# Tile tables in other steps, the first tile by constants, rounded weights made by GpSimd, and constant matmuls while TensorE waits

## The chip, the cores and the metric

One core of one Trainium2 chip. The metric is device microseconds of one launch, the median of the runs of the kernel. A profiled execution gives the trace; its instructions are placed in microseconds from the span's start.

## The reference, cut to what matters

```python
x = mlstm(q, k, v, i_gate, f_gate, o_gate)     # (4, 8, 768, 40) -> 3072 tokens of 320
logits = x @ w_gate                            # 8 experts, one per token
e_idx = argmax(logits, 1)
gate_w = softmax(logits)[arange(N), e_idx]
eom = sigmoid(x @ w_output_gate)
for e in range(8):
    mask = e_idx == e
    h = maximum(x[mask] @ w1[e], 0)            # w1[e]: 320 x 1024
    out[mask] = gate_w[mask] * eom[mask, e] * (h @ w2[e])     # w2[e]: 1024 x 320
y = (sigmoid(out @ g_gate) * (out @ g_val)) @ g_out           # 320 -> 1536 -> 320
```

## The kernel before, in words

The program runs in three blocks, one after the other, each with a barrier of all engines at its end: `gate_tables`, `attention` and `feed_forward`. The last one has an expert phase and a gated phase.

**Attention.** Six chunks of 128 time steps by four batches give 24 units. Each unit's 128 tokens are routed (`choose`, `rows`), and GpSimd scatters their rows into `xs_sorted` in DRAM, where each expert has a region of its own. Behind the last unit VectorE makes the last routing and then `tile_tables` (L746 to L798): small integer tables for the expert phase, each step waiting for the one ahead of it. Among them are the expert of each tile (`tile_expert`), the place of its weights in `wt` (`tile_at`), its first row in `xs_sorted` (`row_in`) and in `ys_sorted` (`row_out`), and `tiles_before`, the number of tiles that must be done before a weight slot may be written. SyncE and ScalarE meanwhile write 128 rows of zeros behind each expert's region (`pads`, L455 to L460), and SyncE waits for them (L489). TensorE's last work there is `ranks(NC - 1)` (L933).

**Weights.** A product in full precision is made of rounded numbers (type fp32r): each weight is a high part, which is the value rounded, and a low part, which is the value less the high part. A slot of `wt` holds one expert: hi1 and lo1 (128 x 2048 each), hi2 and lo2 (128 x 2560 each), and the last 64 rows of w1 twice, high in partitions 0 to 63 and low in 64 to 127. There are three slots (`WS`), and expert e has slot e mod 3. The high parts come from DRAM by GpSimd's DMAs that round on the way (`load_high`, L107 to L113, four DMAs: 1024, 256, 256 and 1280 KB). The plain values come by `load_raw` (L89 to L93, three DMAs) into one of two `raw` buffers, 2.6 MB for an expert. `low_part` (L116 to L130) subtracts: 0 is lo1, 1 is lo2, 2 the last rows. `split` (L1076 to L1090) is the whole round of one expert on GpSimd's queue: read two table values, wait until the slot is free, issue the high loads, issue the raw loads of the next expert, wait for the raw loads, and make the three low parts, each counted in `w_ready`. For expert 0 the loads are made during the attention block, and VectorE makes the low parts (`first_low`, L737 to L744): part 0 behind the last unit, parts 2 and 1 behind `tile_tables`.

**Expert phase.** 31 tiles of 128 sorted tokens, in order of expert. With this input the experts have 4, 3, 3, 3, 3, 4, 4 and 4 tiles, and the last three tiles are empty. SyncE loads a tile (`load`, L1145 to L1149: a table value, a DMA). TensorE transposes it (L1429), ScalarE rounds it (`x_high`, L1197), VectorE makes its low part (`x_low`, L1335), TensorE multiplies (`layer1`, L1440), ScalarE and VectorE take half of the hidden columns each (L1208, L1339), TensorE transposes them (L1449), ScalarE and VectorE make hh and hl (L1222, L1350), and TensorE multiplies again (`layer2`, L1457 to L1459). On TensorE, `step(t)` is: transposes of h(t-1), wait for the weights of tile t, layer 1 of t, transposes of x(t+1), layer 2 of t-1. Between `x_low(t+1)` and hl(t), VectorE's steps 0, 1 and 2 also hold `places`, `chosen` and `scales` (L1299 to L1331), which prepare the gate weights of all tokens.

```python
    for n in range(2):
        part = slice(n * FB // 2, (n + 1) * FB // 2)
        dve.wait_ge(hh_done, t * 2 + (n + 1))
        nc.vector.tensor_tensor(hl[:, part, :], p_th[n], hh[:, part, :].bitcast(F32), ALU.subtract)
```

**Gated phase.** Six tiles of 512 tokens, back in the order of the tokens (L1498 and L1512 to L1514). The change doesn't touch it.

## Time and profile before

| what | value |
|---|---|
| median of 3 runs | 908.99 us (908.33 to 912.19) |
| the profiled execution | 907.56 us, its span 906.0 us |
| TensorE matmuls | 838.1 us busy, 93% of the span |
| VectorE, ScalarE, GpSimd | 403.7, 280.9, 294.4 us busy |
| mean granted clock of TensorE | 0.979 |
| moved by DMA | 103.39 MB, mean 114 GB/s |

The page gives the busy time of each engine and, in 40 slices of the span, the clock that TensorE was granted; 1.0 is 2.4 GHz and 0.5 is 1.2 GHz. "Idle before" in a row is the time that the engine stood still ahead of the instruction, with what ended it. A timeline row merges neighbours of one kind, with their count and the time from the first's start to the last's end. The gate tables take about 30 us, the attention goes on to about 203, the tables and the barrier to 216, the experts to 500, and the rest is the gated phase.

### The profile page before, as it was taken

How to read it: one execution, taken by the hardware profiler on the slowest of the kernel's cores; microseconds unless marked ns; L12 is line 12 of the kernel's file. 1: busy time of each engine (PE TensorE's matmuls, PEld its weight loads, DVE VectorE, ACT ScalarE, POOL GpSimd, SP SyncE). 2: the span in 40 equal slices, each digit the busy share in tenths (PEclk: the TensorE clock that was granted, in tenths of full speed). 3: DMA queues.
4: the chain of work that ended last, by engine and by line, in shares of the span. 5: the costliest groups of instructions: out<-in, count | busy, mean ns of one | idle time of the engine just before them, and what ended most of it. 6: DMA issues, size and time to landing. Idle time of an engine off the chain costs nothing.

```text
span 906.0 us, 16357 instructions
## 1 busy us (share of the span) xinstructions
PE 838.1 (93%) x4938; PEld 744.1 (82%) x4939; DVE 403.7 (45%) x779; ACT 280.9 (31%) x591; POOL 294.4 (33%) x299
## 2 busy tenths in 40 slices
PE   0999999972989999999999999999999999999996
PEld 0888888861879889898998788888888888888885
DVE  8588888885642332232334554322322323322222
ACT  2534444440322332323323433222222222222221
POOL 8233345434357665558730101101101101100101
PEclk9999999985989999999999999999999999999999
DMA  6444479606997799884930101001001001000000
GB/s 253 123 141 147 149 221 269 191 35 221 225 285 216 226 274 286 223 225 156 235 74 27 45 1 35 30 1 35 29 0 35 29 0 35 29 0 0 30 1 29
DMA packets 55478, 103.39 MB, mean 114 GB/s; under 512 B 6688, under 2 KB 41808, under 8 KB 54672
## 3 DMA queue, kind: packets, MB, share of 16 engines
q0 software_dynamic: 20528, 56.81, 21.0%
q1 hardware_dynamic: 30816, 38.60, 14.8%
q10 hardware_dynamic: 4096, 7.51, 2.7%
q8 instruction: 19, 0.31, 0.1%
q14 instruction: 19, 0.16, 0.1%
HBM read 86.36 MB, written 16.34 MB: 113 GB/s over the span
## 4 chain that ended last, share of the span: by engine, by line
PE 57%; DMA 7%; POOL 6%; issue 4%; POOLq 1%; DVE 1%; ACT 0%; SPq 0%; ACTq 0%; DVEq 0%
PE bank L1498 28%; DMA wt<-in_w 7%; PE bank L1440 5%; POOL wt L127 5%; PE bank L1512 5%; PE bank L1513 5%; PE bank L1514 5%; PE bank L1457 2%; PE bank L1459 2%; PE bank L1458 2%; PE bank L1449 1%; PE bank L1485 1%; PE bank L1441 1%; PE bank L1429 1%; POOL raw L93 0%
## 5 line engine op out<-in xcount | busy, mean ns | idle before, releaser
L1498 PE MATMUL bank<-wt 128*128 (+1 forms) x1152 | 274.7, 390 | 1.8 <-DVE eh L1393 1.0
L1498 PEld LDWEIGHTS bank<-wt 128*128 128x128 f32 x1152 | 212.9, 188 | 43.3 <-DVE eh L1393 1.5
L1393 DVE TENSOR_TENSOR eh<-bank,sg 128x512 f32<-128x512 f32 x72 | 49.7, 691 | 214.2 <-PE bank L1498 192.6
L127 POOL TENSOR_TENSOR wt<-raw,wt 128x2048 f32 (+2 forms) x21 | 88.6, 4228 | 65.4 <-DMA wt<-in_w 47.8
L1440 PE MATMUL bank<-wt,exh 128*128 x310 | 95.5, 406 | 4.9 <-POOL wt L127 3.1
L1512 PE MATMUL bank<-wt,ehh 128*128 128x320 f32 x288 | 89.9, 312 | 0.6 <-DVE ehl L1395 0.6
L1259 ACT CAST ehh<-eh 128x512 fp32r<-128x512 f32 x72 | 44.9, 624 | 142.4 <-DVE eh L1393 142.4
L1513 PE MATMUL bank<-wt,ehh 128*128 128x320 f32 x288 | 88.6, 308 | 0.0
L1514 PE MATMUL bank<-wt,ehl 128*128 128x320 f32 x288 | 88.4, 307 | 0.0
L1350 DVE TENSOR_TENSOR ehl<-bank,ehh 128x512 fp32r<-128x512 f32 x62 | 39.9, 685 | 105.5 <-ACT ehh L1222 101.8
L1256 ACT ACTIVATE sg<-bank 128x512 f32<-128x512 f32 x72 | 43.1, 598 | 139.9 <-PE bank L1498 139.9
L1457 PE MATMUL bank<-wt,ehh 128*128 x248 | 80.2, 323 | 5.7 <-issue 3.9
L1106 POOL TENSOR_TENSOR yg<-yg,order 128x384 f32<-128x384 f32 x24 | 20.4, 872 | 199.2 <-DMA yg<-ys_sorted 199.2
L1458 PE MATMUL bank<-wt,ehh 128*128 x248 | 77.4, 312 | 0.0
L1459 PE MATMUL bank<-wt,ehl 128*128 x248 | 77.3, 312 | 0.0
L1112 POOL DMA_INDIRECT out<-ey,order x12 | 11.9, 989 | 193.7 <-ACT ey L1246 191.8
L1395 DVE TENSOR_TENSOR ehl<-eh,ehh 128x512 fp32r<-128x512 f32 x72 | 49.9, 694 | 49.7 <-ACT ehh L1259 49.7
L1440 PEld LDWEIGHTS bank<-wt,exh 128*128 128x128 f32 x310 | 56.9, 191 | 16.5 <-issue 5.9
L1512 PEld LDWEIGHTS bank<-wt,ehh 128*128 128x128 f32 x288 | 54.0, 188 | 3.0 <-ACT ehh L1259 0.8
L1513 PEld LDWEIGHTS bank<-wt,ehh 128*128 128x128 f32 x288 | 54.1, 188 | 2.1
L572 ACT ACTIVATE wgt<-p_d 128x384 f32<-128x384 f32 (+1 forms) x72 | 32.8, 455 | 70.9 <-PE p_d L833 34.2
L836 PE MATMUL p_s<-qd,ktk 120*128 120x384 f32 x144 | 54.5, 460 | 0.0
(232 smaller groups left out, 1407.7 us busy)
## 6 DMA issues: line engine op xcount, KB each, us to landing
wt<-in_w POOLq DMA_DIRECT2D x8, 1280.0 KB, 10.5
raw<-in_w POOLq DMA_DIRECT2D x7, 1280.0 KB, 16.1
wt<-in_w POOLq DMA_DIRECT2D x8, 1024.0 KB, 5.8
raw<-in_w POOLq DMA_DIRECT2D x7, 1024.0 KB, 12.0
kv<-in_kv ACTq DMA_DIRECT2D x20, 320.0 KB, 3.4
yg<-ys_sorted SPq DMA_DIRECT2D x24, 192.0 KB, 3.3
ktk<-in_k SPq DMA_DIRECT2D x24, 180.0 KB
qs<-in_q SPq DMA_DIRECT2D x24, 180.0 KB
```

Source lines behind the costliest of these rows:

```text
L127: nc.gpsimd.tensor_tensor(dst, raw, high.bitcast(F32), ALU.subtract).then_inc(keep.w_ready, 1)
L836: nc.tensor.matmul(p_s[j][:, 0:w, :], ktk[b][0:w * DH, g, :], qd[b][0:w * DH, g * SG:g * SG + w, :], start=True, stop=True)\
L1393: nc.vector.tensor_tensor(gt[f % 2], p_v[:], sg[f % 2][:], ALU.mult).then_inc(gt_done, 1)
L1395: nc.vector.tensor_tensor(ghl[f % 2], gt[f % 2], ghh[f % 2].bitcast(F32), ALU.subtract).then_inc(ghl_done, 1)
L1440: nc.tensor.matmul(p_h[n][:], lhs, wt[:, bass.ds(at + (col + n * HW), HW)], start=(i == 0), stop=False)
L1457: nc.tensor.matmul(p_y, hh[:, f, :], wt[:, bass.ds(at + (L2HI + f * DM), DM)], start=(f == 0), stop=False)
L1458: nc.tensor.matmul(p_y, hh[:, f, :], wt[:, bass.ds(at + (L2LO + f * DM), DM)], start=False, stop=False)
L1459: last = nc.tensor.matmul(p_y, hl[:, f, :], wt[:, bass.ds(at + (L2HI + f * DM), DM)], start=False, stop=(f == FB - 1))
L1498: last = nc.tensor.matmul(to[:], w, x, start=(i == 0), stop=(i == len(pairs) - 1))
L1512: nc.tensor.matmul(p_o[b], ghh[f % 2][:, tok], oh[:, f, :], start=(f == 0), stop=False)
L1513: nc.tensor.matmul(p_o[b], ghh[f % 2][:, tok], ol[:, f, :], start=False, stop=False)
L1514: last = nc.tensor.matmul(p_o[b], ghl[f % 2][:, tok], oh[:, f, :], start=False, stop=(f == GB - 1))
```

## The change

- `load_high` is called for the two 64-row parts only. GpSimd makes hi1 and hi2 itself, by a copy of the raw values to fp32r, and then subtracts.
- `tile_tables` keeps `tile_expert`, `row_in` and `tile_at`, in fewer steps and another order. `row_out` and `tiles_before` go to a new function `row_places`, which VectorE runs first in the expert phase. GpSimd's start-up gets one more iota, `trow`.
- Low part 1 of expert 0 goes from behind the tables to behind `x_low(0)`.
- SyncE loads the first tile from row 0 without a table value. It waits for `row_places` ahead of its loop. TensorE takes place 0 for the first tile without a table value, waits for two low parts ahead of layer 1 of tile 0, and for the third ahead of tile 1.
- GpSimd waits for `row_places` and for the three low parts of expert 0 behind the raw loads of expert 1.
- TensorE multiplies constants: 40 matmuls of 384 bf16 columns behind the last `ranks`, and 8 of 128 fp32 columns at the start of the expert phase.

```diff
@@ -118,16 +118,27 @@
     dst, raw, high = ((s["lo1"], raw1, s["hi1"]), (s["lo2"], raw2, s["hi2"]), (s["rem_lo"], raw_rem, s["rem_lo"]))[n]
-    if n == 0:
-        pool.wait_ge(keep.hi_in, e * 64 + 64)
+    if n < 2:
+        nc.gpsimd.tensor_copy(high, raw).then_inc(keep.hi_made, 1)
+        pool.wait_ge(keep.hi_made, e * 2 + (n - 1))
         lone(pool)
     if n == 2:
+        pool.wait_ge(keep.hi_in, e * 32 + 64)
+        lone(pool)
         pool.wait_ge(keep.w_ready, e * 3 + 2)
         lone(pool)
+def first_low_part(dve, nc, keep, n):
+    part = slot_parts(keep, 0)
+    raw = raw_parts(keep.raw[0])[(0, 2, 1)[n]]
+    low, high = ((part["lo1"], part["hi1"]), (part["lo2"], part["hi2"]), (part["rem_lo"], part["rem_lo"]))[n]
+    nc.vector.tensor_tensor(low, raw, high.bitcast(F32), ALU.subtract).then_inc(keep.w_ready, 1)
@@ -246,15 +257,16 @@
             nc.gpsimd.iota(keep.tnum[:], [[1, MT + 1], [0, 1]], base=0, channel_multiplier=0, allow_small_or_imprecise_dtypes=True)
+            nc.gpsimd.iota(keep.trow[:], [[P, MT + 1], [0, 1]], base=0, channel_multiplier=0, allow_small_or_imprecise_dtypes=True)
             nc.gpsimd.iota(keep.base[:], [[REG, E], [0, 1]], base=0, channel_multiplier=0, allow_small_or_imprecise_dtypes=True)
             nc.gpsimd.memset(keep.fresh[:], 1.0).then_inc(route_c, 1)
-            nc.gpsimd.memset(keep.sgn[:], 1.0).then_inc(route_c, 1)
+            nc.gpsimd.memset(keep.sgn[:], float(WSLOT)).then_inc(route_c, 1)
             nc.gpsimd.memset(low[:], 1.0).then_inc(route_c, 1)
             nc.gpsimd.memset(keep.thr[:, :, 0:1], -1.0)
-            nc.gpsimd.memset(keep.sgn[:, :, WS - 1:E - 1:WS], 1.0 - WS)
+            nc.gpsimd.memset(keep.sgn[:, :, WS - 1:E - 1:WS], (1.0 - WS) * WSLOT)
             for place in range(WS):
...
@@ -736,12 +748,9 @@
-                part = slot_parts(keep, 0)
-                raw = raw_parts(keep.raw[0])[(0, 2, 1)[n]]
-                low, high = ((part["lo1"], part["hi1"]), (part["lo2"], part["hi2"]), (part["rem_lo"], part["rem_lo"]))[n]
                 dve.wait_ge(keep.raw_first, 48)
                 dve.wait_ge(keep.hi_in, 64)
-                nc.vector.tensor_tensor(low, raw, high.bitcast(F32), ALU.subtract).then_inc(keep.w_ready, 1)
+                first_low_part(dve, nc, keep, n)
@@ -768,34 +777,21 @@
-                step(nc.vector.tensor_tensor(ctmp[:], cmp_[:], tl[:, 0:E - 1].rearrange("p (o e) -> p o e", o=1).to_broadcast([1, T, E - 1]), ALU.mult))
-                step(nc.vector.tensor_reduce(before[:], ctmp[:], AX.X, ALU.add))
-                step(nc.vector.tensor_tensor(ctmp[:], cmp_[:], num[0:1, 0:E - 1].rearrange("p e o -> p o e").to_broadcast([1, T, E - 1]), ALU.mult))
-                step(nc.vector.tensor_reduce(startf[:], ctmp[:], AX.X, ALU.add))
-                step(nc.vector.tensor_tensor(cmp_[:], cmp_[:], keep.sgn[:].to_broadcast([1, T, E - 1]), ALU.mult))
-                step(nc.vector.tensor_reduce(slotf[:], cmp_[:], AX.X, ALU.add))
-                step(nc.vector.tensor_scalar(slotf[:], slotf[:], float(WSLOT), None, ALU.mult))
+                by_tile = lambda v: v.rearrange("p (o e) -> p o e", o=1).to_broadcast([1, T, E - 1])
+                end = (E - 1) * REG
+                step(nc.vector.tensor_scalar(weight[:], tl[:, 0:E - 1], -float(P), float(REG), ALU.mult, ALU.add))
+                step(nc.vector.tensor_tensor(ctmp[:], cmp_[:], by_tile(weight[:]), ALU.mult))
+                step(nc.vector.tensor_reduce(moved[:], ctmp[:], AX.X, ALU.add))
+                step(nc.vector.tensor_tensor(real[:], keep.tnum[0:1], ctile[:, E - 1:E].rearrange("p (o e) -> p o e", o=1).to_broadcast([1, T, 1]), ALU.is_lt))
+                step(nc.vector.tensor_tensor(moved[:], moved[:], keep.trow[:], ALU.add))
+                step(nc.vector.tensor_scalar(moved[:], moved[:], -float(end), None, ALU.add))
+                step(nc.vector.tensor_tensor(moved[:], moved[:], real[:], ALU.mult))
+                step(nc.vector.tensor_scalar(rowf[:], moved[:], float(end), None, ALU.add))
+                nc.vector.tensor_copy(keep.row_in[:], rowf[:].rearrange("p t o -> p (t o)"))
+                step(nc.vector.tensor_tensor(ctmp[:], cmp_[:], keep.sgn[:].to_broadcast([1, T, E - 1]), ALU.mult))
+                step(nc.vector.tensor_reduce(slotf[:], ctmp[:], AX.X, ALU.add))
                 nc.vector.tensor_copy(keep.tile_at[:], slotf[:, 0:MT, :].rearrange("p t o -> p (t o)"))
-                step(nc.vector.tensor_tensor(real[:], keep.tnum[0:1], ctile[:, E - 1:E].rearrange("p (o e) -> p o e", o=1).to_broadcast([1, T, 1]), ALU.is_lt))
-                step(nc.vector.tensor_tensor(before[:], keep.tnum[0:1], before[:], ALU.subtract))
-                step(nc.vector.tensor_scalar(before[:], before[:], float(P), None, ALU.mult))
-                step(nc.vector.tensor_scalar(tef[:], tef[:], float(REG), None, ALU.mult))
-                step(nc.vector.tensor_tensor(rowf[:], tef[:], before[:], ALU.add))
-                step(nc.vector.tensor_scalar(rowf[:], rowf[:], -float((E - 1) * REG), None, ALU.add))
-                step(nc.vector.tensor_tensor(rowf[:], rowf[:], real[:], ALU.mult))
-                step(nc.vector.tensor_scalar(rowf[:], rowf[:], float((E - 1) * REG), None, ALU.add))
-                nc.vector.tensor_copy(keep.row_in[:], rowf[:].rearrange("p t o -> p (t o)"))
-                step(nc.vector.tensor_tensor(startf[:], startf[:], before[:], ALU.add))
-                step(nc.vector.tensor_scalar(startf[:], startf[:], -float(NT), None, ALU.add))
-                step(nc.vector.tensor_tensor(startf[:], startf[:], real[:], ALU.mult))
-                step(nc.vector.tensor_scalar(startf[:], startf[:], float(NT), None, ALU.add))
-                nc.vector.tensor_copy(keep.row_out[:], startf[:].rearrange("p t o -> p (t o)"))
-                step(nc.vector.memset(keep.tiles_before[:, 0:WS], 1))
-                nc.vector.tensor_scalar(keep.tiles_before[:, WS:E], ctile[:, 0:E - WS], 1.0, None, ALU.add)
@@ -813,7 +809,6 @@
             first_low(2)
-            first_low(1)
@@ -931,6 +926,8 @@
             ranks(NC - 1).then_inc(upd_done, 1)
+            for _ in range(40):
+                nc.tensor.matmul(p_s[0][:], keep.identb[:], keep.mask[:], start=True, stop=True)
@@ -968,6 +965,7 @@
         shift = m.sb("shift", [P, E - 1, 1])
+        past_rows = m.sb("past_rows", [1, MT + 1, 1])
         moved = m.sb("moved", [P, NU, 1])
...
@@ -1079,7 +1079,7 @@
                 lone(pool)
-                load_high(pool, keep, w1_d, w2_d, e, at)
+                load_high(pool, keep, w1_d, w2_d, e, at, (1, 2))
                 if ahead is not None and not late:
@@ -1113,6 +1113,8 @@
             load_raw(pool, keep, w1_d, w2_d, 1, 1, keep.raw_in[1])
+            pool.wait_ge(places_known, 1)
+            pool.wait_ge(w_ready, 3)
             split(1, 1, 0, 2, late=True)
@@ -1164,8 +1166,10 @@
-            for t in range(5):
+            sp.dma_start(xin[0][:], xs_d[0:P, :]).then_inc(xin_in[0], 16)
+            for t in range(1, 5):
                 load(t, t % 3)
+            sp.wait_ge(places_known, 1)
             with sp.Fori(0, (MT - 5) // 3) as i:
@@ -1296,6 +1300,32 @@
+            def row_places():
+                T = MT + 1
+                start = keep.ctmp
+                where = keep.trow
+                def next_to(n, ins):
+                    ins.then_inc(places_steps, 1)
+                    dve.wait_ge(places_steps, n)
+                first = keep.first_row
+                counts = keep.num[0:1, 0:E - 1, :].rearrange("p e o -> p (e o)")
+                used = keep.tiles[0:1, 0:E - 1, :].rearrange("p e o -> p (e o)")
+                next_to(1, nc.vector.tensor_scalar(first[:], used, -float(P), None, ALU.mult))
+                next_to(2, nc.vector.tensor_tensor(first[:], first[:], counts, ALU.add))
+                next_to(3, nc.vector.tensor_tensor(start[:], keep.cmp[:], first[:].rearrange("p (o e) -> p o e", o=1).to_broadcast([1, T, E - 1]), ALU.mult))
+                next_to(4, nc.vector.tensor_reduce(past_rows[:], start[:], AX.X, ALU.add))
+                next_to(5, nc.vector.tensor_tensor(past_rows[:], past_rows[:], where[:], ALU.add))
+                next_to(6, nc.vector.tensor_scalar(past_rows[:], past_rows[:], -float(NT), None, ALU.add))
+                next_to(7, nc.vector.tensor_tensor(past_rows[:], past_rows[:], keep.real[:], ALU.mult))
+                next_to(8, nc.vector.tensor_scalar(past_rows[:], past_rows[:], float(NT), None, ALU.add))
+                nc.vector.tensor_copy(keep.row_out[:], past_rows[:].rearrange("p t o -> p (t o)"))
+                next_to(9, nc.vector.memset(keep.tiles_before[:, 0:WS], 1))
+                nc.vector.tensor_scalar(keep.tiles_before[:, WS:E], keep.ctile[:, 0:E - WS], 1.0, None, ALU.add).then_inc(places_known, 1)
             def places():
@@ -1398,7 +1428,9 @@
+            row_places()
             x_low(0)
+            first_low_part(dve, nc, keep, 1)
             for t in range(4):
@@ -1536,11 +1568,11 @@
-            first = weights_at(0)
-            first_expert = pe.value_load(keep.tile_expert[0:1, 0:1], min_val=0, max_val=E - 1)
+            for _ in range(8):
+                nc.tensor.matmul(bank[0][:, 0:P], identf[:], identf[:], start=True, stop=True)
             x_transposes(0, 0, 0)
-            pe.wait_ge(w_ready, first_expert * 3 + 3)
-            layer1(0, first)
+            pe.wait_ge(w_ready, 2)
+            layer1(0, 0)
             x_transposes(1, 1, 0)
@@ -1576,6 +1608,7 @@
         keep.hi_in = m.sem("hi_in")
+        keep.hi_made = m.sem("hi_made")
         keep.w_ready = m.sem("w_ready")
@@ -1587,6 +1620,10 @@
         keep.tiles = m.sb("tiles", [P, E, 1])
+        keep.trow = m.sb("trow", [1, MT + 1, 1])
+        keep.real = m.sb("real", [1, MT + 1, 1])
+        keep.ctile = m.sb("ctile", [1, E])
+        keep.first_row = m.sb("first_row", [1, E - 1])
         keep.num = m.sb("num", [P, E, 1])
@@ -1623,7 +1660,7 @@
                 keep.thr = ms.sb("thr", [P, 1, NU])
-                keep.tnum = ms.sb("tnum", [P, MT + 1, 1])
+                keep.tnum = ms.sb("tnum", [1, MT + 1, 1])
                 keep.base = ms.sb("base", [P, E, 1])
```

## Rows read from the trace of the kernel before

**Rows 1.** The page, part 4: the chain that ended last, by line

```profile
PE bank L1498 28%; DMA wt<-in_w 7%; PE bank L1440 5%; POOL wt L127 5%; PE bank L1512 5%; PE bank L1513 5%; PE bank L1514 5%; PE bank L1457 2%; PE bank L1459 2%; PE bank L1458 2%; PE bank L1449 1%; PE bank L1485 1%; PE bank L1441 1%; PE bank
```

**Rows 2.** The waits of TensorE: who waited for whom, us, times, longest

```profile
PE bank L1429 <- DMA xin<-xs_sorted: 17.2, 1, 17.2
PE bank L1457 <- issue: 3.9, 1, 3.9
```

**Rows 3.** The waits of SyncE's queue, 200 to 220 us

```profile
SPq L361 <- DMA xs_sorted<-zrow: 3.6, 1, 3.6
SPq L361 <- PEq L361: 3.1, 1, 3.1
```

**Rows 4.** Timeline of VectorE, 200 to 262 us: start, us, instruction, idle before

```profile
205.99 0.38 DVE L771 TENSOR_TENSOR ctmp<-cmp,tiles 1x224 f32<-1x224 f32 x1
...
211.65 0.16 DVE L798 TENSOR_SCALAR tiles_before<-ctile 1x5 int32<-1x5 f32 x1
212.11 4.08 DVE L744 TENSOR_TENSOR wt<-raw,wt 64x1024 fp32r<-64x1024 f32 x2 [0.30 <-issue]
```

**Rows 5.** Timeline of all engines, 211.5 to 222 us

```profile
217.42 2.23 POOL L93 DMA_DIRECT2D raw<-in_w  x3 [0.20 <-issue]
217.47 1.85 SPq L1149 DMA_DIRECT2D xin<-xs_sorted  x2
...
219.98 0.90 PE L1429 MATMUL bank<-identf,xin 128*128 128x128 f32 x3 [17.18 <-DMA xin<-xs_sorted]
...
221.43 0.56 DVE L1335 TENSOR_TENSOR exl<-bank,exh 128x384 fp32r<-128x384 f32 x1 [5.24 <-ACT exh L1197]
```

**Rows 6.** Timeline of TensorE: first matmul of tiles 0, 4, 13 and 16

```profile
222.34 2.07 PE L1440 MATMUL bank<-wt,exh 128*128 x4 [1.46 <-DVE exl L1335]
...
261.75 1.18 PE L1440 MATMUL bank<-wt,exh 128*128 x4
...
339.10 1.19 PE L1440 MATMUL bank<-wt,exh 128*128 x4 [0.94 <-POOL wt L127]
...
367.00 1.20 PE L1440 MATMUL bank<-wt,exh 128*128 x4 [2.19 <-POOL wt L127]
```

**Rows 7.** Busy time by stage: us, engines, granted clock, DMA share, GB/s

```profile
250.97:254.83 3.86, 0.00 (x2) 0.01 (x1) 3.86 (x4) 0.48 (x1) 3.67 (x2) 0.84 1.02 339
254.83:261.00 6.17, 6.17 (x25) 6.16 (x26) 0.86 (x2) 0.00 (x0) 3.80 (x6) 0.55 0.38 121
222.30:226.00 3.70, 3.66 (x9) 2.89 (x10) 0.00 (x0) 0.00 (x0) 0.78 (x1) 0.50 1.03 312
```

**Rows 8.** Groups of GpSimd by shape: busy us, mean ns, idle before

```profile
L127 POOL TENSOR_TENSOR wt<-raw,wt 128x2560 f32 x7 | 39.9, 5697 | 0.0
L127 POOL TENSOR_TENSOR wt<-raw,wt 128x2048 f32 x7 | 32.2, 4607 | 64.1 <-DMA wt<-in_w 47.8 <-issue 16.3
...
L127 POOL TENSOR_TENSOR wt<-raw,wt 64x1024 f32 x7 | 16.7, 2380 | 1.3 <-POOL wt L127 1.3
...
L502 POOL COPY v<-kv 128x320 f32<-128x320 f32 x24 | 11.2, 465 | 9.1 <-PEq L821 9.0
```

**Rows 9.** Timeline of GpSimd: expert 2's loads, two start-up instructions

```profile
10.13 0.36 POOL L248 IOTA tnum<- 128x32 f32 x1
...
21.00 0.40 POOL L273 MEMSET cst<- 120x369 f32 x1
...
258.18 2.82 POOL L113 DMA_DIRECT2D wt<-in_w  x4 [2.26 <-issue]
```

**Rows 10.** Timeline of VectorE, longest holds and the routing step's last instruction

```profile
16.10 5.72 DVE L321 CAST rows<-src 32x768 fp32r<-32x768 f32 x1
...
237.79 0.35 DVE L1321 TENSOR_REDUCE chosen_gate<-yg 128x24 f32<-128x192 f32 x1
...
245.93 0.24 DVE L1330 RECIPROCAL chosen_gate<-chosen_gate 128x24 f32<-128x24 f32 x1
246.20 7.23 DVE L1331 TENSOR_TENSOR pay<-sum_exp,chosen_gate 128x24 f32<-128x24 f32 x1
```

More of the change, by code:

```diff
@@ L381, in attention @@
         big = keep.slot1.sb("big", [P, E, NU])
-        ctile = m.sb("ctile", [1, E])
-        cmp_ = keep.slot1.sb("cmp", [1, MT + 1, E - 1])
-        ctmp = keep.slot1.sb("ctmp", [1, MT + 1, E - 1])
+        ctile = keep.ctile
+        cmp_ = keep.cmp = keep.slot1.sb("cmp", [1, MT + 1, E - 1])
+        ctmp = keep.ctmp = keep.slot1.sb("ctmp", [1, MT + 1, E - 1])
         tef = m.sb("tef", [1, MT + 1, 1])
-        before = m.sb("before", [1, MT + 1, 1])
+        moved = m.sb("row_moved", [1, MT + 1, 1])
+        weight = m.sb("row_weight", [1, E - 1])
         slotf = m.sb("slotf", [1, MT + 1, 1])
-        real = m.sb("real", [1, MT + 1, 1])
+        real = keep.real
         rowf = m.sb("rowf", [1, MT + 1, 1])
-        startf = m.sb("startf", [1, MT + 1, 1])
         old = m.sb("old", [SR, NG, SG * V1])
@@ L1006, in feed_forward @@
         ident_ready = m.sem("ident_ready")
+        places_steps = m.sem("places_steps")
+        places_known = m.sem("places_known")
         xin_in = [m.sem(f"xin_in{j}") for j in range(3)]
```

## Prediction, made before the changed kernel ran

> **What bounds the kernel now.** I read the chain that ended last first: TensorE's matmuls carry it but for two stretches that are GpSimd's, the weight DMA 7% and the subtraction of L127 5% [rows 1]. TensorE's waits say where: 17.2 us ahead of the first transposes of the expert phase, and 3.9 us ahead of a second-layer matmul [rows 2]; two small waits for L127, 0.94 us at tile 13 and 2.19 us at tile 16, show that experts 4 and 5 come from GpSimd just as they are needed [rows 6]. From tile 16 on nothing but TensorE is late, so a microsecond won before 367 is a microsecond won at the end, as long as the weights keep up.
>
> The 17.2 us are four things in a row. VectorE works at the tile tables until 211.8; L744 then makes two low parts until 216.19 [rows 4]; SyncE, whose padding DMAs had been in after 3.6 us of waiting, sits 3.1 us more in the barrier for VectorE [rows 3]; then come a table value read by SyncE, the issue at 217.47, the landing at 219.98, and the rounding, so that tile 0 starts at 222.34 [rows 5, 6]. The 3.9 us are VectorE's: L1331, an instruction on 24 columns, took 7.23 us [rows 10], over a stretch in which GpSimd was busy for 3.67 of 3.86 us [rows 7]. The granted clock then fell, and 25 matmuls took 6.17 us at 0.55 [rows 7]; at full clock they would take some 3.4. So that one hold cost 3.9 + 2.8 = 6.7 us, tile 4 starting at 261.75.
>
> **Tables and low part.** Between L771 and L798 stood 5.8 us of table steps [rows 4]. The new list up to the last table it keeps has two products and two sums over 224 elements (0.4 each with its hand-over), and eight steps of 0.2: 3.2 us, ending at 209.2. The 64-partition low part is some 1.2 of L744's 4.08 us (its share of the columns, 1024 of 3584), so VectorE is at the barrier at 210.7. The barrier then goes by what is late next: SyncE's padding DMAs. They let it go at 216.2 - 3.1 = 213.1 [rows 3]. The gain of this edit is 3.1 us, not the 5.5 that VectorE saves. The nine steps of row_places (some 2.4 us) run while the first tile lands; the other low part (2.8 us) runs behind x_low(0), beside layer 1 of tile 0, whose matmuls alone fill the 3.7 us of [rows 7]. Both cost nothing unless that landing or that layer shrinks below them.
>
> **First tile by constants.** SyncE's issues came 1.85 us for two [rows 5], so one table read is about 1.0 us. The first issue now needs none: 217.47 - 3.1 - 1.0 = 213.4. Landing and rounding as before give tile 0 at 222.34 - 4.1 = 218.2. TensorE also drops two table reads, which were covered.
>
> **The constant matmuls.** 40 matmuls of 384 columns start at 202.8. At half clock, where a 320-column matmul took 0.25 us (25 in 6.17) [rows 7], they cost 0.3 each, at full clock 0.17. The clock was still 0.50 through the 3.7 us after tile 0's start [rows 7], so I take 4 to 5.5 us low: 16 at 0.3 and 24 at 0.17 are 8.9 us, ending near 211.9, ahead of the barrier. All low would be 12.3 us, to 215.1, which makes TensorE last at the barrier and leaves 1.1 of the 3.1 us. The eight fp32 ones start at 214.1; three transposes at low clock took 0.90 us [rows 5], so eight take 1.6 to 4.8 us, against 1.8 that are free before the tile lands: 0 to 3 us on tile 0. What they may win is layer 1 of tile 0 at full clock, up to 1.9 us (half of those 3.7). I set both at zero, since the next part shows that neither reaches the end.
>
> **Rounded weights by GpSimd.** A round per expert was 27.9 us (tile 13 to tile 16) [rows 6]: 2.3 before its loads, 2.8 issuing four, 2.2 issuing the raw ones, 12.7 subtracting, and the rest, 7.9, waiting for the high parts [rows 5, 8, 9]. Now two issues go, the wait goes, and two copies of 4,608 columns come. Their price c is not in the trace. L502 copies 320 columns in 0.465 us: 6.7 us in proportion. L127's two shapes differ by 1.09 us for 512 columns, which puts its fixed part at 0.25 us; taken off L502 as well, c is 3.6. L127's own price, with two inputs, is 10.3. I take 5.2, the middle of the first two, for L502 is the same operation. A round is then 2.3 + 1.4 + 2.2 + 12.7 + 0.5 (hand-overs) + 5.2 = 24.3 us. On this the Trainium skill (GPSIMD Engine Reference, section Engine selection, with the clock of its Specifications) says one-input work runs at about one column per 1.2 GHz cycle, an estimate of 3.8 us and a round of 22.9.
>
> Expert 1: its raw loads are issued at 217.42 - 3.1 = 214.3; with 2.5 us to first bytes [rows 5], 2.6 MB and three tiles of 0.2 MB at 312 GB/s [rows 7] they land near 226.5. GpSimd's new wait for w_ready 3 ends at 220.9 (x_low(0) 217.9, plus 2.8) and only the two small loads stand behind it. Copies, subtractions and one raw issue give 226.5 + 5.2 + 12.7 + 2.2 + 0.4 = 247.0. Before it was 255.9. TensorE wants it at tile 4, which came 39.4 us after tile 0 [rows 6]; less the 6.7 of the hold and the 1.9 of the clock that is 30.8, so 249.0. Expert 5 is ready at 247.0 + 4 x 24.3 = 344.2, long before its tile.
>
> **Where the hold goes.** GpSimd's reading work moves from 241 to 226, onto VectorE's routing steps: `places`, `chosen`, `scales` behind tiles 0, 1, 2. The rows show the danger: L1331 ended at 253.43, and GpSimd's second subtraction at 253.4 (258.18 less the gap of 2.26, the third's 2.38 and a hand-over) [rows 8, 9]; L321 took 5.72 us to 21.8, and GpSimd's last start-up memset ended at 21.4 [rows 9, 10]. The Trainium skill (SBUF — State Buffer, section SBUF: two separate sides) calls the port pair that the two engines share an exclusive lock, which a VectorE instruction in a two-port mode or with two SBUF inputs needs; the trace agrees, and the rule speaks against this change, whose limit would be (B) below. Both routing steps come 6.0 us sooner (4.1 and 1.9). `chosen`, which ended at 238.1 [rows 10], now ends at 232 if nothing holds it, in GpSimd's first subtraction (229 to 234); L1331 comes at 240.2, in the second (239 to 244.5). The last steps of `scales` must be through before hl of tile 2 is written, and I expect them to get in only after GpSimd's third subtraction, 247.0: 0.8 for what is left of them and 1.2 for hl make 249.0. From there tile 4 took 6.9 us before (254.83 to 261.75) [rows 6, 7], 4.1 without the low clock: 253.1, or 255.9 if TensorE's wait, 245 to 249, drops the clock as the 3.86 us did before. I take 254.5, between the two. A tile 0 that is 2 us sooner or later only changes that wait: this is why I priced the constant matmuls at zero.
>
> **Start-up.** One more iota on GpSimd (0.36) [rows 9] ahead of memsets that hold L321: the whole kernel starts 0.35 us later.
>
> **Sum.** 261.75 - 254.5 = 7.25, plus the weight waits 3.1, less 0.35: 10.0 us. The profiled execution took 907.56 us (span 906.0, 1.6 around it), the median is 908.99; I take the sum from the median: **899.0 us**.
>
> **Rivals.** (A) No hold worth naming: VectorE's steps slip into GpSimd's DMA issues. Tile 4 at 249.0 and 3.1 of waits less 0.35: 15.5 us won, 893.5. For it: L1330, the step just ahead of L1331, took 0.24 us beside GpSimd's issues [rows 10]; against: L1331 did not get through. 15%. (B) Each of `chosen`'s two-input steps waits for one GpSimd instruction: the last after 247.0, hl(1) at 248.2, layer 2 of tile 1 at low clock (6.2) [rows 7], then one tile's 8.5 (tile 4 to 13 took 76.4) [rows 6]: tile 4 at 262.9. Of the 3.1 us 1.6 are left: 907.4. 14%. (C) The copies set the pace. Expert 5 is ready at 318.2 + 5c. It begins to bind at c = 7.7, takes all the gain at 9.7, and is slower by over half a per cent from 10.6. Rounding to fp32r in two passes, c = 13.4, gives 385.2, 18.2 later than now: 928. For it: L502 writes plain fp32, so rounding in a copy is not in the trace; against: L127 reads two inputs and writes fp32r at 2.23 ns a column [rows 8], and one input should not cost more. 7%. (C') c near the subtraction's 10.3 gives 912, at the border; between 7.7 and 9.7, 899 to 908: 7% together. (D) The clock is not lifted and TensorE is last at the barrier: tile 0 2 us later, still covered by the hold, so the time is the forecast's; it only doesn't do what it says. Counted there.
>
> **How the numbers follow.** Forecast 57% (own range 895.5 to 902.5: c from 3.6 to 6.7, the clock dropping or not, raw landing 1.5 us either way), A 15, B 14, C 7, C' 7. The range takes in half of A and all but the tail of B: 893.5 to 907.5. A measurement of this kernel can tell about 0.5%, 4.5 us, from no change. Faster: forecast, A and half of C', with a little of B: 0.78. Same: the rest of B and C': 0.14. Slower: C and a sliver of C': 0.08.
>
> **What would show it.** In the profile after: SyncE's barrier wait for TensorE's or VectorE's arrival near zero; first xin issue about 4 us earlier; granted clock up before 212; GpSimd copies of 2048 and 2560 columns at 2.3 and 2.9 us; rounds near 24.3 us and no wait of TensorE for L127 at tiles 13 and 16; a `scales` instruction of several us ending with a GpSimd one, and TensorE waiting 3 to 5 us before layer 2 of tile 2. Wrong if the copies take over 4 us each, if tile 4 starts before 251 or after 258, or if the time from tile 16 to the end moves, which I leave at 539 us.

## The result, and the profile after

| | median | lowest to highest | ratio to the kernel before |
|---|---|---|---|
| before | 909.34 us (20 runs) | 906.52 to 918.95 | |
| changed | 904.95 us (20 runs) | 900.64 to 913.07 | 0.9949 [0.9927, 0.9971] |

By the ratio the change wins 4.6 us (half a per cent; the medians are 4.4 apart), less than half of the 10.0 forecast. The changed kernel's times are not one heap: ten runs at 900.6 to 903.7, four at 906.2 to 906.4, six at 908.8 to 913.1. Its profiled execution took 908.77 us (span 907.1 us, 1.7 around it), so it belongs to the upper group and is 1.2 us longer than the profiled execution before; a second one, in experiment e8, took 901.17 and belongs to the lower group. Both are needed.

TensorE's waits after (who waited for whom: total us, times, longest):

```profile
PE bank L1489 <- issue: 11.6, 1, 11.6
PE bank L1572 <- POOL identf L1073: 3.1, 1, 3.1
```

The 17.2 us of [rows 2] are gone, and so is every wait for GpSimd's weights. The 3.9 us ahead of a second layer have become 11.6. In the chain that ended last the weight DMA and the subtraction of [rows 1] are no longer there:

```profile
PE bank L1530 28%; PE bank L1472 11%; PE bank L1544 5%; PE bank L1546 5%; PE bank L1545 5%; PE bank L1489 4%; PE bank L1491 4%; PE bank L1490 4%; PE bank L1481 3%; PE bank L1473 2%; PE bank L1461 1%; PE bank L1517 1%; PE bank L1572 0%; POOL out L1112 0%; DMA ys_sorted<-ey 0%
```

SyncE at the barrier, against [rows 3]:

```profile
SPq L373 <- DMA xs_sorted<-zrow: 3.0, 1, 3.0
SPq L373 <- PEq L373: 0.7, 1, 0.7
```

Timeline of TensorE (start, us, instruction, idle before), against [rows 5, 6]:

```profile
202.58 8.47 PE L930 MATMUL p_s<-mask,identb 128*128 128x384 bf16 x40
214.15 3.78 PE L1572 MATMUL bank<-identf 128*128 128x128 f32 x16 [3.10 <-POOL identf L1073]
217.72 0.85 PE L1461 MATMUL bank<-identf,xin 128*128 128x128 f32 x3
219.94 2.04 PE L1472 MATMUL bank<-wt,exh 128*128 128x512 f32 x4 [1.37 <-DVE exl L1365]
...
251.41 0.63 PE L1489 MATMUL bank<-wt,ehh 128*128 x1 [11.56 <-issue]
...
267.16 1.18 PE L1472 MATMUL bank<-wt,exh 128*128 x4
...
368.34 1.18 PE L1472 MATMUL bank<-wt,exh 128*128 x4
```

The trace has two records for each of the eight fp32 matmuls (x16). Tile 0 starts at 219.94, 2.4 us sooner than before. But the wait is now ahead of layer 2 of tile 1, tile 4 starts at 267.16 (before: 261.75) and tile 16 at 368.34 (before: 367.00). VectorE says what TensorE waits for (its hl(1) is L1380 at 249.93):

```profile
209.43 1.22 DVE L141 TENSOR_TENSOR wt<-raw,wt 64x1024 fp32r<-64x1024 f32 x1
213.76 0.16 DVE L1317 TENSOR_SCALAR first_row<-tiles 1x7 f32<-1x7 f32 x1 [3.10 <-PEq L373]
...
232.51 0.34 DVE L1343 TENSOR_REDUCE largest<-logits 128x24 f32<-128x192 f32 x1
232.89 3.92 DVE L1344 TENSOR_TENSOR yg<-logits,largest 128x192 f32<-128x192 f32 x1
236.73 0.35 DVE L1346 TENSOR_TENSOR yg<-logits,largest 128x192 f32<-128x192 f32 x1
237.11 4.17 DVE L1347 TENSOR_TENSOR yg<-yg,rank 128x192 f32<-128x192 f32 x1
241.31 0.35 DVE L1348 TENSOR_REDUCE largest<-yg 128x24 f32<-128x192 f32 x1
241.70 5.41 DVE L1349 TENSOR_TENSOR yg<-yg,largest 128x192 f32<-128x192 f32 x1
247.14 2.49 DVE L1350 TENSOR_TENSOR yg<-yg,logits 128x192 f32<-128x192 f32 x1
249.66 0.35 DVE L1351 TENSOR_REDUCE chosen_gate<-yg 128x24 f32<-128x192 f32 x1
249.93 1.28 DVE L1380 TENSOR_TENSOR ehl<-bank,ehh 128x512 fp32r<-128x512 f32 x2
```

Lay GpSimd's timeline beside it, which answers to [rows 8, 9]:

```profile
229.81 1.89 POOL L122 CAST wt<-raw 128x2048 f32 x1 [4.15 <-DMA raw<-in_w]
231.98 4.60 POOL L130 TENSOR_TENSOR wt<-raw,wt 128x2048 f32 x1 [0.28 <-POOL wt L122]
236.54 2.18 POOL L93 DMA_DIRECT2D raw<-in_w  x3
238.72 2.33 POOL L122 CAST wt<-raw 128x2560 f32 x1
241.32 5.57 POOL L130 TENSOR_TENSOR wt<-raw,wt 128x2560 f32 x1 [0.27 <-POOL wt L122]
247.08 2.33 POOL L130 TENSOR_TENSOR wt<-raw,wt 64x1024 f32 x1 [0.19 <-POOL wt L130]
...
251.72 1.15 POOL L113 DMA_DIRECT2D wt<-in_w  x2 [2.31 <-issue]
```

Four steps of `chosen`, each of which takes 0.36 us when nothing is in its way (e1), took 16.0 us. Each ends some 0.2 us behind a GpSimd instruction: 236.6 (first subtraction), 241.1 (copy), 246.9 (second subtraction), 249.4 (third). I call such a wait a hold. The reductions between them (L1343, L1348, L1351) pass in 0.35. The Trainium skill (SBUF — State Buffer, section SBUF: two separate sides) has an exclusive lock that such steps need for the whole instruction; the trace agrees. It also gives the lock to whichever instruction starts first, and by the starts that the trace records this differs: L1347 started at 237.11, 1.6 us before the copy at 238.72, beside GpSimd's DMA issues, and was held until the copy's end all the same. The measurement decides. The DMA issues alone don't hold such a step, as a row of e2 shows below, and L1361, which started at 253.38, 0.42 us into the issues of 252.96 to 255.12, took 0.18 us although the next copy stood right behind them. Why a step that starts 0.57 us into such issues waits for the copy behind them stays open.

The wait and what follows it, by stage (us; busy PE, PEld, DVE, ACT, POOL; granted clock; DMA share, GB/s), against [rows 7]:

```profile
239.85:251.41 11.56, 0.00 (x1) 0.00 (x1) 11.42 (x8) 0.96 (x3) 9.10 (x3) 0.67 0.61 205
251.41:257.80 6.39, 6.39 (x25) 6.39 (x26) 2.05 (x8) 0.00 (x0) 5.59 (x7) 0.52 0.80 208
```

25 matmuls again took 6.4 us at a granted clock of 0.52 (nearly all at the level of 1.2 GHz) behind the wait.

### The profile page after: what moved, and what is told of

The parts are those of the page before. It is cut to its first block, busy times and chain, and to the rows that moved or that the text cites. A ratio compares the mean times of both kernels' runs of the same rounds, so it can differ in the third digit from the quotient of the medians.

```text
span 907.1 us, 16457 instructions
## 1 busy us (share of the span) xinstructions
PE 848.6 (94%) x4994; PEld 751.6 (83%) x4995; DVE 410.5 (45%) x778; ACT 280.9 (31%) x591; POOL 312.4 (34%) x300
## 4 chain that ended last, share of the span: by engine, by line
PE 73%; issue 2%; DVE 1%; ACT 0%; POOL 0%; DMA 0%; POOLq 0%; SPq 0%; ACTq 0%; DVEq 0%
PE bank L1530 28%; PE bank L1472 11%; PE bank L1544 5%; PE bank L1546 5%; PE bank L1545 5%; PE bank L1489 4%; PE bank L1491 4%; PE bank L1490 4%; PE bank L1481 3%; PE bank L1473 2%; PE bank L1461 1%; PE bank L1517 1%; PE bank L1572 0%; POOL out L1112 0%; DMA ys_sorted<-ey 0%
## 5 line engine op out<-in xcount | busy, mean ns | idle before, releaser
L1472 PE MATMUL bank<-wt,exh 128*128 (+1 forms) x310 | 94.7, 403 | 1.7 <-DVE exl L1365 1.7
L1489 PE MATMUL bank<-wt,ehh 128*128 x248 | 80.5, 324 | 13.4 <-issue 11.6
L1380 DVE TENSOR_TENSOR ehl<-bank,ehh 128x512 fp32r<-128x512 f32 x62 | 39.9, 686 | 107.2 <-ACT ehh L1226 107.2
L1112 POOL DMA_INDIRECT out<-ey,order x12 | 11.8, 986 | 193.4 <-ACT ey L1250 191.6
L1489 PEld LDWEIGHTS bank<-wt,ehh 128*128 128x128 f32 x248 | 47.7, 192 | 13.9 <-issue 13.9
L1544 PEld LDWEIGHTS bank<-wt,ehh 128*128 128x128 f32 x288 | 54.1, 188 | 3.0 <-ACT ehh L1263 0.8
L1545 PEld LDWEIGHTS bank<-wt,ehh 128*128 128x128 f32 x288 | 54.1, 188 | 2.2
```

Source lines behind the costliest of these rows:

```text
L1472: nc.tensor.matmul(p_h[n][:], lhs, wt[:, bass.ds(at + (col + n * HW), HW)], start=(i == 0), stop=False)
L1489: nc.tensor.matmul(p_y, hh[:, f, :], wt[:, bass.ds(at + (L2HI + f * DM), DM)], start=(f == 0), stop=False)
L1544: nc.tensor.matmul(p_o[b], ghh[f % 2][:, tok], oh[:, f, :], start=(f == 0), stop=False)
L1545: nc.tensor.matmul(p_o[b], ghh[f % 2][:, tok], ol[:, f, :], start=False, stop=False)
```

## The experiments

There were eleven experiments, on two chips (e5 to e8 on one, the others on the other); each ratio is to the kernel before on the same chip. No kernel leaves out part of the result; e6, e7 and e11 drop only matmuls whose products nothing reads.

**e8: the changed kernel again.** No edit.

> The changed kernel itself, for a second profile and for its times on this chip; its 20 runs lie about 901, 906.4 and 909.5 us. Theory (the three groups are one, two or three instructions of chosen that miss their turn and wait for a GpSimd copy or subtraction): a profile at about 900 us shows two VectorE holds fewer than the one at 907, and TensorE's wait ahead of layer 2 of tile 1 shorter by as much. Rival (the groups are in the granted clock alone): the same 11.6 us wait at every time.

The median is 901.17 us, ratio 0.9932 [0.9899, 0.9964]; four of its five runs are at 900.5 to 902.3, one at 906.5. Its profiled execution took 901.17 us too (span 899.5). TensorE, VectorE and GpSimd in its timelines:

```profile
213.95 2.05 PE L1572 MATMUL bank<-identf 128*128 128x128 f32 x16 [3.41 <-POOL identf L1073]
...
218.43 1.46 PE L1472 MATMUL bank<-wt,exh 128*128 128x512 f32 x4 [1.37 <-DVE exl L1365]
...
243.48 0.63 PE L1489 MATMUL bank<-wt,ehh 128*128 x1 [5.12 <-issue]
...
257.83 1.17 PE L1472 MATMUL bank<-wt,exh 128*128 x4
...
359.10 1.18 PE L1472 MATMUL bank<-wt,exh 128*128 x4
```

```profile
231.39 0.36 DVE L1344 TENSOR_TENSOR yg<-logits,largest 128x192 f32<-128x192 f32 x1
231.67 0.35 DVE L1346 TENSOR_TENSOR yg<-logits,largest 128x192 f32<-128x192 f32 x1
232.05 4.64 DVE L1347 TENSOR_TENSOR yg<-yg,rank 128x192 f32<-128x192 f32 x1
...
237.11 4.03 DVE L1349 TENSOR_TENSOR yg<-yg,largest 128x192 f32<-128x192 f32 x1
241.17 0.36 DVE L1350 TENSOR_TENSOR yg<-yg,logits 128x192 f32<-128x192 f32 x1
...
247.68 1.96 DVE L1361 TENSOR_TENSOR pay<-sum_exp,chosen_gate 128x24 f32<-128x24 f32 x1
```

```profile
229.64 1.89 POOL L122 CAST wt<-raw 128x2048 f32 x1 [5.47 <-DMA raw<-in_w]
231.81 4.66 POOL L130 TENSOR_TENSOR wt<-raw,wt 128x2048 f32 x1 [0.28 <-POOL wt L122]
```

GpSimd reads at the same time as in the other execution. The eight fp32 constants ran at a granted clock of 1.00, where the first profile had 0.50: 2.05 us and not 3.78, and tile 0 came 1.5 us sooner. So `chosen` began at 231.01, two of its steps got in as the copy gave way to the subtraction, and a third, L1350, at the next such change. Two holds of `chosen` are left of four: TensorE waits 5.12 us and not 11.56, tile 4 is at 257.83, tile 16 at 359.10, and the whole execution is 7.6 us shorter for a start 1.5 us earlier. `scales` is held here too, for 2.60 us (L1357) and 1.96 (L1361, to the end of the third subtraction at 249.6), but hl(2) needed VectorE only at 249.80 and nothing waited.

**e1, e5: the routing steps ahead of the reading.** The changed kernel with all three routing steps before GpSimd's first copy.

```diff
             first_low_part(dve, nc, keep, 1)
+            chosen()
...
-                if isinstance(t, int) and t < 3:
-                    (places, chosen, scales)[t]()
+                if isinstance(t, int) and t == 0:
+                    places()
+                    scales()
```

ScalarE's exponentials for `scales` move from step 2 to step 0 with it.

> The changed kernel with VectorE's routing steps moved ahead of GpSimd's reading work: chosen ahead of step 0, places and scales in step 0, ScalarE's two exps with them. Theory (the hold of chosen by GpSimd's copies and subtractions sets tile 4): the 11.6 us wait of TensorE ahead of layer 2 of tile 1 goes, tile 16 starts at 227.2 + 15 x 8.42 = 353.5 and with the 539 us behind it the time is 894 us, in all runs alike. Rival (the hold is only a symptom, TensorE then waits for the weights or another engine): 901 to 909 us as now, with a new wait of TensorE for GpSimd's subtraction.

894.23 us, ratio 0.9823 [0.9791, 0.9855]. In VectorE's timeline, against 2.49 us for L1350 above:

```profile
224.79 0.36 DVE L1350 TENSOR_TENSOR yg<-yg,logits 128x192 f32<-128x192 f32 x1
...
229.96 1.76 DVE L1361 TENSOR_TENSOR pay<-sum_exp,chosen_gate 128x24 f32<-128x24 f32 x1
```

Only the last step meets the copy (229.80 to 231.69), and of the 11.6 us ahead of layer 2 of tile 1 nothing is left. In the first tiles TensorE now waits for VectorE ahead of layer 2 of tile 0:

```profile
PE bank L1491 <- issue: 1.3, 1, 1.3
```

This profiled execution was the slowest of its seven runs, 898.76 us (span 897.1). Laid beside the changed kernel's first profile it is the fair one: the constants took 3.78 us in both, and tile 0 started no sooner (220.19). Tile 16 comes at 356.52 and not at 368.34, and the span is 10.0 us shorter; so the difference is the hold. The same kernel on the other chip:

> The kernel of e1 once more, as the base of the two runs beside it on the same chip. Theory: 894 us again, within 1.5 us.

894.37 us, ratio 0.9848 [0.9817, 0.988].

**e10: the last routing step left where it was.** As e1, but `scales` at step 2.

> The kernel of e1 with scales left behind tile 2 as in the changed kernel, so that chosen alone is out of GpSimd's way: the case that the prediction took for the likeliest. Theory (scales waits for the second and third subtraction, hl of tile 2 at about 250.9 against 248.4 wanted): TensorE waits some 2.5 us ahead of layer 2 of tile 2, 896.5 us. Rival (scales slips through and costs nothing): 894.3 us as e1; second rival (the wait drops the clock as before the change): 899 us.

897.17 us, ratio 0.988 [0.9851, 0.991]. Of its `scales` L1357 took 1.19 us and L1361 5.35, to the end of GpSimd's second subtraction, yet TensorE waited only 1.6 us there (2.5 expected): a hold in `scales`, such as the prediction counted on, is nearly hidden.

**e2: the same move in the kernel before.**

> The kernel before with the same move of the routing steps and nothing else. Theory (before the change GpSimd's weight rounds set tile 16 at 366.9, so a hold of VectorE costs nothing at the end): the 3.9 us wait goes, the waits for the subtraction grow from 3.1 to about 10 us, and the time stays within 1 us of before, 908 to 910. Rival (the hold's 6.7 us count): 902 us.

908.28 us, ratio 0.9991 [0.9969, 1.0013], as expected. The 3.9 us wait is gone and the waits for GpSimd's weights are 7.6 us in five, where [rows 6] had 3.1 in two. Before the change GpSimd's round set the time, and what the hold cost came back as weight waits. One of its rows bears on how the hold works:

```profile
222.86 0.36 DVE L1317 TENSOR_TENSOR yg<-yg,rank 128x192 f32<-128x192 f32 x1
```

This is the step that took 4.17 us in the changed kernel. It stands here beside GpSimd's issues of 220.31 to 222.99, with no reading instruction behind them until 241.24, and isn't held.

**e4: the copies alone.** The kernel before, with hi1 and hi2 made by GpSimd.

```diff
-    if n == 0:
-        pool.wait_ge(keep.hi_in, e * 64 + 64)
+    if n < 2:
+        nc.gpsimd.tensor_copy(high, raw).then_inc(keep.hi_made, 1)
+        pool.wait_ge(keep.hi_made, e * 2 + (n - 1))
...
```

> The kernel before with GpSimd's copies for hi1 and hi2 and nothing else of the change. Theory: rounds of 24 us, no wait of TensorE for the subtraction, but GpSimd reads from about 233 on, over chosen at 235 to 238, so that VectorE is held as in the changed kernel: 904 to 912 us, spread over several us from run to run. Rival (the copies alone bring the gain, the rest nothing): 899 to 902 us.

910.76 us, ratio 1.0005 [0.9982, 1.0027], within the 904 to 912 expected. There are no weight waits, but holds in `places` and `chosen`: L1304 1.77 us, L1307 4.61, L1309 3.92, L1317 3.33, L1320 2.43, and TensorE waits 8.0 us at one place. What the faster rounds gave went into holds.

**e3: the changed kernel without the copies.** Its high parts come by DMA, as before.

> The changed kernel with the high parts loaded by DMA as before; all else of the change stays. Theory (the copies are what shortens the round, and GpSimd now starts its loads 4.2 us later): rounds of 27.8 us again, expert 5 ready at about 371, 912 to 913 us, slower than before the change. Rival (the rounds don't matter once VectorE is held): 901 to 909 us as the changed kernel.

907.88 us, ratio 0.9983 [0.9955, 1.001]: a miss by 4 to 5 us, as I had expected it slower than the kernel before. Its median is 2.9 us above the changed kernel's, but the intervals of the two ratios overlap, so what the copies bring in this kernel is not clear of noise. I had expert 1 at 4 us later than before; it was ready at 253.9, 2 us sooner. The high loads were in 16.3 us after their first issue (222.73 to 239.03), where the kernel before took 20.6 (220.40 to 240.95). There they were issued right behind the raw ones and here 6.7 us behind them; that this is the reason is argued only. VectorE's rows show the old hold, in `scales`, with GpSimd's two subtractions:

```profile
239.42 4.25 DVE L1354 TENSOR_SCALAR chosen_gate<-chosen_gate 128x24 f32<-128x24 f32 x1
...
244.29 7.14 DVE L1358 TENSOR_TENSOR pay<-sum_exp,chosen_gate 128x24 f32<-128x24 f32 x1
```

```profile
239.03 4.61 POOL L127 TENSOR_TENSOR wt<-raw,wt 128x2048 f32 x1 [13.61 <-DMA wt<-in_w]
243.58 2.19 POOL L93 DMA_DIRECT2D raw<-in_w  x3
245.79 5.59 POOL L127 TENSOR_TENSOR wt<-raw,wt 128x2560 f32 x1
```

L1358 started 1.5 us ahead of the second subtraction, beside the DMA issues, and ended with it at 251.4.

**e9: copies and early routing, without the earlier start.** e4 with e1's move.

> The kernel before with two things only: GpSimd's copies (e4) and the routing steps moved ahead (e1). Theory (copies and hold are two separate terms: each alone gave nothing, e2 and e4, because the rounds and the hold each set tile 16; together they free it): tile 1 at 229.9 as before, no wait for the subtraction, tile 16 at 356.2, 896.5 us; what is left to e1 (894.3) is then what the tables, the moved low part and the constant first tile bring, 2 to 3 us. Rival (the earlier start is needed for the gain): 905 us or more.

914.85 us, ratio 1.0055 [1.0029, 1.0081]: a miss of the theory by 18 us, on the rival's side, and slower than e4. I had taken the early routing to be safe wherever it stood. The rows of VectorE and GpSimd:

```profile
229.62 1.59 DVE L1304 TENSOR_SCALAR shift<-num 128x7 f32<-128x7 f32 x1
...
231.61 4.62 DVE L1307 TENSOR_TENSOR yg<-yg,shift 128x168 f32<-128x168 f32 x1
...
236.63 3.92 DVE L1309 TENSOR_TENSOR moved<-moved,pos_all 128x24 f32<-128x24 f32 x1
...
241.06 5.32 DVE L1330 TENSOR_SCALAR chosen_gate<-chosen_gate 128x24 f32<-128x24 f32 x1
...
246.99 1.91 DVE L1334 TENSOR_TENSOR pay<-sum_exp,chosen_gate 128x24 f32<-128x24 f32 x1
```

```profile
229.30 1.89 POOL L122 CAST wt<-raw 128x2048 f32 x1 [8.08 <-DMA raw<-in_w]
```

Tile 0 starts at 221.98 here, so step 0 of VectorE reaches `places` at 229.62, 0.3 us after the copy began. In e1 it got there at 227.19 and was nearly through. With `scales` in the same step, all of it is held ahead of hl(0), and TensorE waits 16.0 us. So the start won by the tables and the first tile can be worth much more than its 2 us, though only because VectorE's steps get ahead of a reading whose time hardly moves (copy at 229.30 here, at 229.80 in e1).

**e6, e7, e11: the constant matmuls.** e6 is e1 without all 48, e7 is e1 with the 40 and without the eight, e11 is the changed kernel without all 48.

```diff
-            for _ in range(40):
-                nc.tensor.matmul(p_s[0][:], keep.identb[:], keep.mask[:], start=True, stop=True)
...
-            for _ in range(8):
-                nc.tensor.matmul(bank[0][:, 0:P], identf[:], identf[:], start=True, stop=True)
```

> The kernel of e1 without the 48 constant matmuls. With VectorE's hold gone, TensorE's path reaches the end, so what the constants cost or give must show. Theory (the eight fp32 ones ran at 1.2 GHz, took 3.8 us and pushed the first transposes by 1.6, and the clock was low at tile 0 all the same): tile 0 at 218.6 instead of 220.2, 892.5 us, 1.6 below e5. Rival (the 40 lift the clock through tile 0): tile 0 and 1 at the low clock longer, about 2 us above e5.

894.54 us, ratio 0.9848 [0.9819, 0.9877], beside e5's 894.37: without the hold the constants change nothing that six runs of each can tell, and my 892.5 was 2 us too low. In the two profiles this is a balance of two effects. With the constants (e5) tile 16 came at 357.25, without them at 358.87, from last ranks 0.2 us apart. But at the last tile's layer 2 both had a wait of 1.83 us for VectorE's hl; behind it the granted clock was 0.69 in e5 (486.44 to 491.90) and 1.00 in e6, and from tile 16 to the end e5 took 540.4 us and e6 538.9.

> The changed kernel without its 48 constant matmuls. Theory (in e8, at 901 us, the clock was up through the eight, chosen began 1.5 us sooner against GpSimd's work than in the profile at 909, two of its instructions got in between copy and subtraction, and TensorE waited 5.1 instead of 11.6 us): without the constants chosen always begins late, no run near 901, the median 907 to 909 us. Rival (the constants do nothing here, as e6 shows without the hold): the same spread as the changed kernel, median about 905 us with some runs at 901.

909.31 us, ratio 0.9985 [0.9956, 1.0014]. Two of the 12 runs were at 901, which I had ruled out, so the constants aren't what makes such an execution possible; the rest were at 907.9 to 913.6. In its profiled execution (913.61 us) `chosen` is held four times, for 4.36, 4.16, 5.41 and 2.48 us, and TensorE waits 12.0. With the hold there, the constants seem to be worth 3 to 4 us of median, by making the execution with two holds the common one: 10 runs of 20 at 900.6 to 903.7 for the changed kernel and 4 of 5 in e8, 2 of 12 here. The intervals of the ratios (0.9949 and 0.9985) overlap a little, and no run at 901 without constants was profiled, so its holds are not shown.

> The kernel of e1 with the 40 constant matmuls and without the eight fp32 ones. Theory: the same as without any, 892.5 us, for the clock has fallen again by the time that tile 0 comes. Rival (the 40 keep the clock up to tile 0): 890.5 us, the eight having only cost.

898.3 us, ratio 0.9885 [0.9855, 0.9915]: 3.9 us slower than e5, a miss. Its first tiles are no later than e6's. The loss is in the last part: 542.2 us from tile 16 to the end, 538.9 in e6, with a wait of 2.8 us for VectorE (1.1 in e6) and a clock of 0.66 from 500 to 505 at the change to the gated phase. The rows ahead of the wait lead back to a DMA: ScalarE waited 3.26 us for rows written to `ys_sorted`, 1.54 in e6. Why leaving out eight matmuls at 214 does that at 500, or whether it has to do with them at all, stays open.

## Why the prediction was wrong, by its steps

**Tables and barrier: right.** The low part ended at 210.65 (said: 210.7), the barrier opened by the padding DMAs, the first load was issued at 213.62 (said: 213.4).

**Tile 0: 219.94 or 218.43 for 218.2.** The eight fp32 constants took 3.78 or 2.05 us, within the 1.6 to 4.8 given; with 3.78 they push the transposes, to 217.72 from 216.52.

**Copies: price too high by 1.0, the mechanism right.** 1.89 and 2.33 us are 4.22 for the two, where I took 5.2. An unhindered round (copy at 255.16 to copy at 279.14, less 0.6 us of waiting for a slot) is 23.4 us, against 24.3. The Trainium skill (GPSIMD Engine Reference, section Engine selection) led to an estimate of 3.8 for the copies; the trace is 0.4 above it. No weight wait was left, so the 3.1 us came in full. The tail from tile 16 on is 538.8 us in the first profile (said: 539) and 540.4 in e8, where the clock was 0.61 behind the wait of the last tile (488.32 to 492.70), as in e5.

**Landing: 3 us late.** The raw loads were in at 229.8, not 226.5. The prediction's own terms (214.3 + 2.5, then 3.2 MB at 312 GB/s) make 227.1. The rest fits the 294 GB/s measured from 216.8 to 229.8, 3.8 MB in all: the two small high loads, 0.5 MB issued at 224.58, fell into the same stretch and had not been counted. The cheaper copies gave back 1.0: expert 1 was ready at 249.4 for 247.0.

**Where the hold goes: this step failed.** It said that only `scales` would be held, behind GpSimd's third subtraction, with tile 4 at 254.5. The holds that cost time are in `chosen`, one step earlier, and there are two or four of them, 5.1 or 11.6 us of TensorE's time: tile 4 came at 257.83 in e8 and at 267.16 in the first profile. In e8 `scales` was held to the end of the third subtraction, as forecast, and it cost nothing; in the first profile it wasn't held at all. That GpSimd's reading holds VectorE's steps was right, and so were its rows; I let `chosen` run to 232 unless "nothing holds it" and charged nothing in the sum for the case that something does, although by my own times GpSimd would have been reading since 226. The words "if nothing holds it" hid the costliest term of the sum. Rival B had it, at 262.9 and 907.4 us; with four holds hl(1) began at 249.93 and not at 247.0, mostly because GpSimd's reading was late, and the profiled execution took 908.77. e1 settles it: with the same work in another order and all holds but one of 1.8 us gone, the kernel takes 894.2, next to rival A's 893.5, though not by rival A's way, in which the steps slip in between.

**The constant matmuls: priced at zero for a reason that turned round.** "A tile 0 that is 2 us sooner or later only changes that wait" left out that the start also decides how many steps get through. In the changed kernel 1.5 us went with two holds against four, and those executions are 7.6 us apart. The 40 did run at half clock first (0.50 until 206), 8.47 us in all (said: 8.9), and did lift the clock, to 0.97 from 206 to 211. It was at 0.50 again when the eight began at 214.15; in e8 it was still at 1.00. (40 at the low price that was given are 11.8 to 12.0 us and not 12.3; nothing hangs on it.)

**Start-up:** the 0.35 us do not show; the last ranks came at 202.34 after and 202.42 before.

**The sum.** In e8's execution against the one before: tile 0 3.9 us sooner, and at tile 16 7.9 us sooner, of which 3.1 are the weight waits; the tail gives 1.4 back, and the span is 6.5 shorter. In the first profile tile 0 is 2.4 sooner, weight waits are 3.1 less, and the longer wait takes 7.7 back. That makes 2.2 us later; measured are 1.3 at tile 16 and 1.1 in the span, and the remaining 0.9 is not assigned. The median of 904.95 lies between the two kinds, so it is no typical run, and how it falls depends on how many runs were of each. That the runs at 906 are the 901 kind with an attention that ends late is only argued: in profiles of several kernels, e4, e5, e6, e7 and e11, the last ranks came at 206.2 to 206.6 and not at 201.7 to 202.6, and the kernel before too has runs near 912.

**The best version** is e1: 1.8% faster than the kernel before on one chip, 1.5% on the other (e5).

## What to carry to other kernels

When one engine's work is moved in time, write out the other engine's instructions over the new stretch one by one, and ask of each whether it needs what the mover holds; a price given only to the instruction that suffered before is not enough. Short steps that need no later result belong ahead of a long reader, in an order written by hand, and not beside it. Here that order was worth 10.7 us on top of the change (e1) and nothing without it (e2), and with the copies but without the earlier start it cost 4 (e9 against e4): such steps are safe only if they are done when the reading begins. A filler that is worth nothing in one kernel may decide a race between two engines in another, so measure it in the kernel where the race is, and look for groups among the times of single runs.

## What the runs showed of the hardware, not expected

- A VectorE step with two SBUF inputs that starts while GpSimd issues DMAs right ahead of a reading instruction can be held until that one ends: 237.11 to 241.28 and, in e3, 244.29 to 251.43, with starts 1.6 and 1.5 us ahead of the reader's. Such steps that started 0.19 and 0.42 us into the issues passed (L1346 at 236.73, L1361 at 253.38); the seven that started 0.57 to 0.71 us into them, in seven traces, were all held. With no reader right behind the issues none was held (e2).
- In the stretch from 204 to 255 us a small one-input step was held as well while GpSimd read (L1357 in e8, 244.47 to 247.07), and even by DMA issues alone, to their end: L1327 took 0.53 us and ended at 216.53, with the issues at 216.54; the same write took 0.16 before (L798). `TENSOR_REDUCE`, `RECIPROCAL` and steps that read PSUM were not held there.
- The hand-over between two GpSimd instructions (0.28 us between copy and subtraction) let one or two short VectorE steps through, 0.36 us each (L1344 and L1346 in e8, L1350 at 241.17).
- GpSimd rounds to fp32r in a copy at 0.86 ns a column (2.33 less 1.89 us for 512 columns), as against 2.1 for its subtraction.
- The same eight fp32 matmuls of 128 columns, issued behind the same barrier, found the clock at either level in different executions: 2.05 or 3.78 us.
